# The order of GpSimd's work in the split of queries and keys, and two pairs of a gate product

## The diff under test

In each step from 1 on, Pool does the four products of both heads first, and then the four subtractions of both. In step 1 it waits between the two groups until VectorE has made the one-hot rows of that step (`onehot_ready` at 2). The gate's weights are multiplied in the pairs i = 2 and i = 4 of step 0, no longer in i = 0 and i = 2, and ScalarE's copy of their result moves from i = 2 to i = 4.

```diff
-WEIGH_AT = (0, 2)
+WEIGH_AT = (2, 4)
...
                 for a in range(2):
-                    done = 4 * (2 * (n - 1) + a)
+                    done = 8 * (n - 1) + 4 * a
...
                     pool.wait_ge(pool_split, done + 2)
                     pool.tensor_scalar(kk[:, a, :], kk[:, a, :], k_take[:, 0:1], 1.0, ALU.mult, ALU.mult).then_inc(pool_split, 1)
+                if n == 1:
+
+                    pool.wait_ge(onehot_ready, 2)
+                for a in range(2):
+                    done = 8 * (n - 1) + 4 * a
                     pool.wait_ge(pool_split, done + 3)
                     pool.tensor_tensor(qB[r][a][:, :], qq[:, a, :], qA[r][a][:, :].bitcast(F32),
                                        ALU.subtract).then_inc(q_split, 1)
...
-                if n == 0 and i == 2:
+                if n == 0 and i == WEIGH_AT[1]:
                     act.wait_ge(out_gates_ready, 1)
                     act.activation(out_gates[:, :, :],
```

## The computation

```python
q_assign = np.argmax(np.einsum('bhsd,hcd->bhsc', q_n, c_n), axis=-1)
k_assign = np.argmax(np.einsum('bhsd,hcd->bhsc', k_n, c_n), axis=-1)
mask = q_assign[:, :, :, None] == k_assign[:, :, None, :]
scores = np.where(mask, scale * np.matmul(q, k.transpose(0, 1, 3, 2)), -1e9)
attn = softmax(scores)
x = np.matmul(attn, v)                       # 2 x 768 x 512 after the heads are joined
x = (sigmoid(causal_conv5(x, conv_w)) * (x @ w_val)) @ w_out
logits = x @ w_gate                          # 8 experts; a local gate w_local may keep the last one
out = p[e] * (np.maximum(x @ w1[e], 0.0) @ w2[e])
```

## The kernel as it stood

| | before |
|---|---|
| median time | 560.68 us |
| profiled execution, its own time | 560.58 us |
| its span | 558.8 us |
| PE / DVE / ACT / POOL busy, share of the span | 95% / 67% / 52% / 27% |
| PE busy in 28.3 to 36.7 us | 6.01 of 8.4 us |
| PE busy in 100 to 180 us | 79.08 of 80 us |
| Pool's product (L518, L520, L522, L524), mean | 0.85, 0.86, 0.90, 0.91 us |
| Pool's subtraction (L526, L529), mean of 12 | 2.07, 1.85 us |

### Profiler output for the unedited kernel

One profiled execution on the slowest core, in us unless ns is written; L12 is line 12 of the kernel. 1 busy time (PEld: TensorE's weight loads), 2 busy tenths in 40 slices (PEclk: granted clock), 3 DMA queues, 4 the chain that ended last, 5 costly groups with the idle time before them and its releaser, 6 DMA issues.

```text
span 558.8 us, 10394 instructions
## 1 busy us (share of the span) xinstructions
PE 530.6 (95%) x3489; PEld 437.1 (78%) x3490; DVE 374.3 (67%) x682; ACT 288.7 (52%) x507; POOL 148.4 (27%) x138
## 2 busy tenths in 40 slices
PE   3979999999999999899998998999999999999994
PEld 1867777776767677667986788999999999999993
DVE  6596879797978888889986601465656656555551
ACT  3666777777777767676534220433535333334330
POOL 1378173636454551304001440000000000010000
PEclk9999999999999999999999999999999999999998
DMA  8525424233333206003934136417381364564641
GB/s 307 196 70 157 141 86 143 86 140 87 123 105 114 57 1 206 3 1 121 328 100 151 75 133 230 165 42 280 121 284 59 136 228 167 190 208 161 244 141 34
DMA packets 34164, 78.57 MB, mean 141 GB/s; under 512 B 4687, under 2 KB 6735, under 8 KB 34128
## 3 DMA queue, kind: packets, MB, share of 16 engines
q1 hardware_dynamic: 29296, 67.07, 36.3%
q0 software_dynamic: 2240, 6.31, 3.0%
q10 hardware_dynamic: 2592, 4.74, 2.6%
HBM read 63.52 MB, written 12.88 MB: 137 GB/s over the span
## 4 chain that ended last, share of the span: by engine, by line
PE 88%; DVE 4%; issue 3%; DMA 2%; ACT 1%; POOL 0%; SPq 0%; POOLq 0%; DVEq 0%; ACTq 0%
PE sq L1069 21%; PE pv L892 12%; PE misc L874 11%; PE pv L1082 5%; PE pv L1081 5%; PE pv L1086 5%; PE sq L863 3%; PE sq L864 3%; PE st L864 3%; PE st L863 3%; PE misc L1059 1%; DMA kk<-in_kkT 1%; DVE sums L1192 1%; PE st L960 1%; PE sq L960 1%
## 5 line engine op out<-in xcount | busy, mean ns | idle before, releaser
L1069 PEld LDWEIGHTS sq<-rowsT,w_sb 128*128 128x128 f32 x1024 | 116.7, 192 | 2.7 <-DVE rowsT L1389 1.5
L1069 PE MATMUL sq<-rowsT,w_sb 128*128 128x128 f32 x1024 | 117.0, 275 | 1.3 <-DVE rowsT L1389 1.3
L647 ACT ACTIVATE prob<-prob,row_min 128x768 f32<-128x768 f32 x96 | 89.4, 931 | 11.6 <-DVE prob L1180 11.3
L874 PEld LDWEIGHTS misc<-ident,prob 128*128 128x128 f32 x576 | 66.0, 142 | 32.0 <-issue 16.7
L874 PE MATMUL misc<-ident,prob 128*128 128x128 f32 x576 | 82.9, 280 | 4.8 <-ACT probT L639 2.5
L1187 DVE COPY probT<-misc 128x384 f32<-128x384 f32 x96 | 53.4, 556 | 38.3 <-PE misc L874 38.0
L1304 DVE TENSOR_TENSOR w_lo<-w_in,w_hi 128x1024 fp32r<-128x1024 f32 x64 | 74.6, 1221 | 5.9 <-ACT w_hi L756 5.5
L788 ACT ACTIVATE hidden_hi<-sq 128x512 fp32r<-128x512 f32 x32 | 19.1, 597 | 114.0 <-PE sq L1069 114.0
L892 PE MATMUL pv<-probT,v_tok 128*64 128x384 f32 x384 | 72.3, 497 | 3.2 <-ACT lg_tok L626 1.6
L756 ACT ACTIVATE w_hi<-w_in 128x1024 fp32r<-128x1024 f32 x64 | 63.2, 1049 | 20.2 <-DMA w_in<-in_w 8.7
L639 ACT ACTIVATE probT<-misc 128x384 f32<-128x384 f32 x96 | 46.7, 487 | 50.4 <-PE misc L874 50.0
(11 more groups left out here) (213 smaller groups left out, 874.7 us busy)
## 6 DMA issues: line engine op xcount, KB each, us to landing
w_in<-in_w SPq DMA_DIRECT2D x32, 512.0 KB, 4.9
w_sb<-in_w SPq DMA_DIRECT2D x32, 512.0 KB, 3.5
qk<-in_qkT SPq DMA_DIRECT2D x8, 768.0 KB, 5.7
qq<-in_qqT SPq DMA_DIRECT2D x8, 768.0 KB, 4.4
kk<-in_kkT SPq DMA_DIRECT2D x8, 768.0 KB, 6.2
scattered<-blank SPq DMA_DIRECT2D x21, 257.0 KB, 6.3
rows_in<-scattered ACTq DMA_DIRECT2D x18, 257.0 KB, 3.9
v_tok<-in_v SPq DMA_DIRECT2D x16, 192.0 KB, 2.5
```

The lines of the kernel that those rows point to most:

```text
L647: act.activation(p[:, :], p[:, :], ACT.Exp, scale=-1.0, bias=row_min[:, u % KEPT_MIN:u % KEPT_MIN + 1], accum_out=sums[k % 2][:, 2 * (j % ...
L874: mm = pe.transpose(misc[:, g, cols(j)], prob[u % KEPT][:, cols(3 * g + j)], ident[:, :])
L1069: mm = pe.matmul(banks[f // 4][:, (f % 4) * P:(f % 4 + 1) * P], w1_sb[r][:, c, f * P:(f + 1) * P], rowsT[:, c, :], start=(c == 0), stop=(c ...
```

## Timing with the edit

New time over old: 1.0095, so slower.

| | before | after |
|---|---|---|
| median | 560.97 us (6 runs, 560.42 to 568.16) | 568.31 us (6 runs, 565.37 to 571.92) |
| profiled execution, its own time | 560.58 us | 568.7 us |
| its span | 558.8 us | 567.0 us |
| TensorE's mean granted clock in it | 0.997 | 0.988 |

The ratio of after to before is 1.0095, 95% interval 1.0053 to 1.0138: the change makes the kernel slower by about 1%. By the two medians it is 7.3 us, by the ratio 5.3 us, and in the two profiled executions 8.1 us.

A forecast was written before the change was run, and what follows sets the result against it. The prediction took attention from its second step on as TensorE-bound (79.08 of 80 us busy), so the start of step 1's scores counts. 560.7 us plus 1.7 us of later start gave about 562.4 us, range 559.7 to 564.2.

The forecast's parts named there:

- the path that the sum rests on: Step 0 into step 1: choice ends near 31.8 us, Pool at 39.1 instead of 37.35, scores of step 1 1.7 us later.
- collisions between Pool and VectorE: In the choice: subtractions stretched two VectorE operations to 2.08 and 1.50 us (others 0.56); without them 3.8 us instead of 4.76.
- the head start: Before the scores of step 1: 4 us gained earlier become idle TensorE; lost clock might add a microsecond or so.
- The way to the faster side: Choice ends near 29.5 us, Pool at 36.8, later steps give back about 1 us: 559.1 us; chance of faster 0.2.
- a gain from fewer collisions in the later steps: Later attention steps: collisions with subtractions (L526 averages 2.07 us against 1.82) fall away, giving TensorE back about 1 us.

## Looking back

### Why the prediction was wrong

The forecast was slower by 1.7 us, 562.4 us with 559.7 to 564.2 as range; measured were 568.31 us, slower by 7.3 us by the medians and by about 5.3 us by the ratio. The direction was right, the cause that carried the sum was not.

**Main cause.** With Pool's four subtractions back to back, an addition on VectorE of six numbers per partition often does not get in between them. It took 4.83 and 5.05 us in the profiled execution (0.25 and 0.65 us before), TensorE stood still for about 5 us behind each, and its granted clock fell from 1.00 to 0.50. In a second trace of the same kernel the two took 0.48 and 3.54 us. With that addition left out the changed kernel took 559.66 us, 0.9935 of the kernel before [0.9897, 0.9973], and the kernel before without it 0.9931 [0.9894, 0.9969]: each is known to about 0.4%, and within that the change by itself costs nothing measurable. Its 0.95% comes only with the addition, in the holds themselves and in the clock that falls beside them. How the loss divides between the two was summed in one trace and not isolated. Each half of the change loses by itself: with Pool's new order alone the kernel took 568.01 us, 1.0113 of before [1.0052, 1.0175], and with the weights alone moved 566.0 us, 1.0058 [1.0015, 1.0101].

**The step that failed** is the path that the sum rests on: that VectorE's choice of clusters ends so late that Pool's last subtraction ends at 39.1 us instead of 37.35, and that the loads behind it, the one-hot rows and the scores of step 1 come 1.7 us later with it. The choice was put near 31.8 us; it ended at 29.7. TensorE did the moved weights faster (16 products in 1.90 us; the first pair's 16 had taken 3.51), and the choice met no subtraction. Pool did not wait for it at all: its own eight products ended at 30.4 us. Pool ended at 37.6 and the load of qq was issued at 37.65 instead of 37.42, so this term was 0.2 us, not 1.7. The scores of step 1 did start late, at 50.13 instead of 48.06, but TensorE came to them without a wait for the one-hot rows: what had held it was the addition. That the forecast still had the right sign is luck.

How early the choice ends hangs also on TensorE's clock in the first 25 us, which the prediction had not in its sum. With Pool's order changed and the weights left in the first pairs, one trace had the full rate from 15.3 us on (a product of 384 columns every 0.18 us instead of 0.32), and the choice ended at 29.5 there as well.

**What was left out.** The prediction looked at collisions between Pool and VectorE only where they already showed, in the choice, and counted their loss as a gain of the change. It put at nothing, without a reason, what a subtraction could do to any other operation of VectorE: it did not ask which of them would be due in the 7.2 us that Pool now subtracts without a break. The trace of before held the warning: the same addition took 3.13 us at 224.7 us behind one long subtraction of Pool. With a gap of 0.14 us put between the subtractions, the addition took 0.68 us at most behind any of the four in a step; that kernel took 565.72 us all the same, 1.0053 of before [1.0018, 1.0088], as TensorE then waited 4.2 us for the one-hot rows, its clock fell, and each later step took 0.57 us more.

**The idle TensorE and its clock.** That the head start turns into idle time before step 1, and that this may cost clock, was foreseen, at "a microsecond or so". The trace bears the mechanism out, and its size was off: in the kernel with the weights alone moved, 4.71 us of idle time were followed by windows at half clock that cost an estimated 2.7 us; that is the kernel of 566.0 us. With 1.75 us of that wait filled by transposes whose result is not read, the same kernel took 561.11 us, 0.9980 [0.9933, 1.0026], with three of ten runs above 565 us; the two intervals overlap, so this supports the clock's part and does not prove it. In the first profiled execution of the changed kernel there was no idle time before the scores of step 1, as the held addition had used up the head start; the clock cost about 2.4 us in step 0 and 1.7 us in step 1, behind the held additions.

**The way to the faster side** took the choice to end near 29.5 us, which it did, and Pool to end at 36.8, which it could not, as its products end at 30.4. It also assumed a gain from fewer collisions in the later steps. There was none: a step from the third on takes 28.74 us after and 28.73 before.

### What to carry to other kernels

Before two engines' work is regrouped, look for every short operation of the other engine that falls into the new unbroken stretch, above all those whose result a chain waits for; its length in the trace elsewhere (0.16 us here) says nothing of what it takes there (5 us). If such an operation is not needed (adding 1e-9 to a sum of at least 1 changes nothing in float32), take it out: that gave 0.7% in the kernel before. And time won in front of a transfer that does not move is idle time, which can cost more than it is worth if TensorE's clock falls in it.

### What the runs showed of the hardware that was not expected

- An addition of 128x6 on VectorE was held over one or several boundaries between subtractions on GpSimd that follow each other without a gap (1.90, 2.08, 2.73, 3.54, 4.83, 5.05 us), while in the later steps, and twice in step 0, it was let in at the first boundary (0.48 to 0.50 us, and 1.78 where it came right behind the start of a subtraction). What decides this is open: in step 0 it came 0.47 us before a boundary in one execution and was held for 4.83 us, and 0.45 us before it in another and took 0.48 us.
- With 0.14 us between the subtractions it was, in one trace, never held longer than to the end of the one it met (0.50 to 0.68 us in the split).
- A reciprocal of the same 128x6 numbers took 0.18 us in the middle of such a subtraction.
- During or behind 4.2 to 5.2 us without work TensorE's granted clock fell to 0.50, for long enough to cost an estimated 1.7 to 3.1 us. After 3.0 us without work, in the changed kernel without the addition, it stayed at 1.00, but after 3.1 us in a second trace of the changed kernel it fell for a short while, and in the former trace it fell at 18 us, where the last stretch without work had been 1.2 us long. How long TensorE had been idle does not by itself say whether the clock falls.
- In the first 20 to 25 us the granted clock reads 1.00 while products of 384 columns start every 0.32 us, as they do later at 0.50; at full rate they start every 0.17 or 0.18 us. There the spacing shows the rate and the clock row does not.
